# Two-layer fused attention and MLP kernel: products with w_out1 four steps behind the first layer in place of three, and all later work one step later

## What was changed

All lags after the first layer grow by one step. LAG_IN2 also enters HI_BY_ACT, which goes from 21 to 22. The steps of the scores, of `y`, of the output copy and of the activation table move by one as well; NORM_AT, the step at which the attention weights are normalised, and DEPTH stay.

```diff
-    LAG_OUT1, LAG_IN2, LAG_OUT2 = 3, 5, 8
-    STEP_Y, STEP_OUT, STEP_TABLE = 2, 7, 4
+    LAG_OUT1, LAG_IN2, LAG_OUT2 = 4, 6, 9
+    STEP_Y, STEP_OUT, STEP_TABLE = 3, 8, 5
     DEPTH = 4
 
-    S2_AT = ((0, 9),) + tuple((4 * g - 2, 9) for g in range(1, GROUPS))
-    SCORES_AT = ((0, 10),) + tuple((4 * g - 2, 10) for g in range(1, GROUPS))
-    EXP_AT = ((0, 13),) + tuple((4 * g - 2, 14) for g in range(1, GROUPS))
+    S2_AT = ((0, 10),) + tuple((4 * g - 2, 10) for g in range(1, GROUPS))
+    SCORES_AT = ((0, 11),) + tuple((4 * g - 2, 11) for g in range(1, GROUPS))
+    EXP_AT = ((0, 14),) + tuple((4 * g - 2, 15) for g in range(1, GROUPS))
     NORM_AT = ((1, 2),) + tuple((4 * g - 1, 2) for g in range(1, GROUPS))
```

## The program it belongs to

```python
def mab(q, kv):                        # attention with 32 inducing points, C = 128
    s = scale * (q @ kv.transpose(0, 2, 1))
    a = np.exp(s - s.max(-1, keepdims=True))
    a /= a.sum(-1, keepdims=True) + 1e-09
    return a @ kv
h = mab(I, x)                          # x: 12480 tokens x 128
x = mab(x, h)
h1 = x @ w_in1;  y = np.maximum(0.01 * h1, h1) @ w_out1               # 128 -> 2048 -> 128
h2 = y @ w_in2;  out = (h2 * (1 / (1 + np.exp(-1.702 * h2)))) @ w_out2  # 128 -> 2048 -> 128
```

## Where the time went without the edit

| | before |
|---|---|
| time, median of 3 | 952.16 us (952.15 to 953.04) |
| profiled execution, its own time | 952.64 us |
| its span | 950.5 us |
| PE busy | 941.5 us (99%) |
| DVE busy | 744.9 us (78%) |
| ACT busy | 680.2 us (72%) |
| PE in the chain that ended last | 95% |

### One profiled run, no edit

The page is one execution under the profiler, slowest core; times in us unless marked ns, Lnnn a source line. Parts: engine busy times, 40 slices in busy tenths (PEclk is TensorE's granted clock), DMA queues, the critical chain, the costliest instruction groups (busy, mean ns, idle before and its releaser), DMA issues.

```text
span 950.5 us, 12436 instructions
## 1 busy us (share of the span) xinstructions
PE 941.5 (99%) x4508; PEld 767.8 (81%) x4508; DVE 744.9 (78%) x1368; ACT 680.2 (72%) x1315; POOL 24.8 (3%) x43
## 2 busy tenths in 40 slices
PE   8999999999999999999999999999999999999998
PEld 6668788888788888878888878888878888888887
DVE  3679788877779777779777779878788877777774
ACT  4687687776686776777767777777768777768676
POOL 5400000000000000000000000000000000000000
PEclk9999999999999999999999999999999999999999
DMA  9200000000000000000000010000000000100000
GB/s 361 88 1 12 18 6 23 14 10 23 13 11 21 3 22 22 2 23 17 7 22 18 6 23 13 11 22 14 10 23 1 22 23 1 23 21 3 16 12 16
DMA packets 48061, 23.68 MB, mean 25 GB/s; under 512 B 32640, under 2 KB 47488, under 8 KB 47488
## 3 DMA queue, kind: packets, MB, share of 16 engines
q1 hardware_dynamic: 47568, 22.38, 8.4%
q10 hardware_dynamic: 432, 0.51, 0.2%
HBM read 10.60 MB, written 6.39 MB: 18 GB/s over the span
## 4 chain that ended last, share of the span: by engine, by line
PE 95%; ACT 2%; DVE 1%; DMA 1%; issue 0%; SPq 0%; DVEq 0%
PE ps L508 10%; PE ps L528 9%; PE ps L511 9%; PE ps L509 9%; PE ps L532 9%; PE ps L529 9%; PE ps L469 9%; PE ps L467 9%; PE ps L466 9%; PE ps L486 9%; DMA x_t<-x_transposed 1%; PE ps L345 1%; ACT leaky L615 1%; PE ps L430 1%; ACT relu_hi L614 1%; PE ps L355 0%
## 5 line engine op out<-in xcount | busy, mean ns | idle before, releaser
L635 ACT ACTIVATE gelu<-ps 128x512 f32<-128x512 f32 (+1 forms) x400 | 236.2, 591 | 241.0 <-PE ps L532 239.4
L816 DVE TENSOR_TENSOR gelu_lo<-gelu,gelu_hi 128x512 fp32r<-128x512 f32 (+1 forms) x400 | 270.6, 677 | 151.1 <-ACT gelu_hi L636 150.8
L805 DVE TENSOR_TENSOR relu_lo<-leaky,relu_hi 128x512 fp32r<-128x512 f32 (+1 forms) x400 | 271.4, 679 | 19.0 <-ACT leaky L615 6.0
L636 ACT ACTIVATE gelu_hi<-ps 128x512 fp32r<-128x512 f32 (+1 forms) x400 | 234.4, 586 | 0.0
L617 ACT ACTIVATE leaky<-ps 128x512 f32<-128x512 f32 (+1 forms) x379 | 226.8, 598 | 0.0
L803 DVE CAST relu_hi<-leaky 128x512 fp32r<-128x512 f32 (+1 forms) x379 | 155.1, 409 | 10.5 <-ACT leaky L617 10.5
L469 PE MATMUL ps<-relu_lo,w_out_hi 128*128 128x512 f32 (+1 forms) x400 | 155.2, 388 | 1.5 <-DVE relu_lo L805 1.5
L508 PE MATMUL ps<-gelu_hi,w_out_lo 128*128 128x512 f32 (+1 forms) x400 | 155.1, 388 | 0.0
L528 PE MATMUL ps<-y_hi,w_in_lo 128*128 128x512 f32 (+1 forms) x400 | 154.4, 386 | 0.5 <-ACT gelu_hi L636 0.5
L511 PE MATMUL ps<-gelu_lo,w_out_hi 128*128 128x512 f32 (+1 forms) x400 | 154.0, 385 | 0.0
L467 PE MATMUL ps<-relu_hi,w_out_hi 128*128 128x512 f32 (+1 forms) x400 | 153.9, 385 | 0.0
(11 more groups left out here) (112 smaller groups left out, 596.4 us busy)
## 6 DMA issues: line engine op xcount, KB each, us to landing
x_t<-x_transposed SPq DMA_DIRECT2D x5, 960.0 KB, 12.8
a_stack<-hi_t SPq DMA_DIRECT2D x176, 16.0 KB, 1.8
a_stack<-lo_t SPq DMA_DIRECT2D x176, 16.0 KB, 1.8
w_out_sb<-w_out SPq DMA_DIRECT2D x2, 1024.0 KB, 13.5
w_in_sb<-w_in SPq DMA_DIRECT2D x2, 1024.0 KB, 15.1
out_chunks<-out_sb SPq DMA_DIRECT2D x3, 240.0 KB, 2.7
out_chunks<-out_sb SPq DMA_DIRECT2D x3, 224.0 KB, 2.7
out_chunks<-out_sb SPq DMA_DIRECT2D x3, 208.0 KB, 2.7
```

What stands on the lines that cost most here:

```text
L805: nc.vector.tensor_tensor(relu_lo[:, p % DEPTH, 0:w], leaky[:, p % DEPTH, 0:w], relu_hi[:, p % DEPTH, 0:w].bitcast(fp32), ALU.subtract).th ...
L816: nc.vector.tensor_tensor(gelu_lo[:, f % DEPTH, 0:w], gelu[:, f % DEPTH, 0:w], gelu_hi[:, f % DEPTH, 0:w].bitcast(fp32), ALU.subtract).the ...
```

## A guess before measuring

The prediction took TensorE to bound the kernel where the change acts. 952.16 us plus 0.41 for the start's additional step minus 0.2 for waits on relu_lo gave 952.4 us, range 951.6 to 953.4 us.

## Timing with the edit

Slower: a run takes 0.51% more time than it did.

The changed kernel takes 957.49 us (median of 6 runs, 956.44 to 958.78) against 952.2 us for the kernel before beside it: ratio 1.0051, 95% interval 1.0041 to 1.0062. The change costs 5.3 us, and the time lies above the range of 951.6 to 953.4 us.

The account below looks back on a forecast made before the run.

Parts of the forecast that it names:

- An engine that never waits: From 500 to 700 us TensorE's records leave no gap, so a longer lag can't speed it up; no change there.
- what is left is the start and the end of the pipeline: Outside the full stretch, only the pipeline's start (0.41 us cost, 0.2 us gain) and its unchanged drain were counted.
- The additional step in the start: Before w_in2 begins, ScalarE sets the pace; 22 steps in place of 21 cost TensorE 1.31 - 0.90 = 0.41 us.
- The waits on relu_lo: At the products with w_out1, an additional step of slack takes away 0.2 us of the matmuls' own 1.5 us waits.
- The drain: At the pipeline's end, distances between products with w_out1, w_in2 and w_out2 stay as before, so the cost is the same.
- A slower end by the ring: Lag equals the four buffers; VectorE's normalising stalls TensorE 0.9 us in six later chunk groups, 5.4 us; slower: chance 0.05.

## Afterwards

### Why the prediction was wrong, and what the time went into

**The main cause.** The changed kernel loses 5.3 us (ratio 1.0051), and most of it is TensorE waiting for the next chunk's input, `a_stack`. From the first product of chunk 3 to that of chunk 24, the last, it takes 772.36 us against 767.92, 4.44 us more, and 3.55 us of these are waits of the first product of a chunk. SyncE issues, in program order, the stores of a finished output chunk and then the sixteen loads of the next half of `a_stack`. The stores wait for VectorE's output copy, which the change puts one step (2.27 us) later against the first layer, and the loads behind them wait as well. They need 16 x 0.63 = 10.1 us to be issued, at times 11.3 us, and 1.1 to 2.5 us more until the last has landed. In the kernel before they landed 0.4 to 4.7 us ahead of their use. The change takes 2.27 to 2.4 us of this room in most chunks and 1.35 us in every fourth (save the last chunk), which had only 0.4 to 1.5 us: chunks 4, 8 and 12 had 0.47, 0.37 and 1.02 us, and there TensorE now stands for 1.07, 1.03 and 0.46 us. With the loads issued ahead of the stores, and all else of the change kept, the time came back from 957.49 to 953.79 us; the same reordering in the kernel before gave 952.42, no change.

**"An engine that never waits" can't be sped up, so "what is left is the start and the end of the pipeline": the step that failed.** The forecast put the steady part at no cost and gave the moved output copy no term; from chunk 3 to chunk 24 that part lost 4.44 us. That TensorE was never waiting there in the kernel before was read rightly: it ran 1636 matmuls from 130 to 500 us, and its trace shows no wait of theirs. But a full engine can't be sped up and can still be starved. What had to be asked of every other engine was not whether it has idle time (VectorE and ScalarE do) but how long before its use each input arrives. SyncE's queue doesn't appear among the busy engines, and its room of 0.4 us in the tightest chunk was never looked up. That room was smaller than the 1.35 us by which the loads of such a chunk moved.

**The additional step in the start: 0.41 us forecast.** From the first product of the first layer to the first of chunk 3 took 86.10 us before and 84.49 us after, with one step of nine products (9 x 0.227 = 2.04 us) moved behind that point; 84.49 + 2.04 - 86.10 = 0.43 us. ScalarE still makes relu_hi and leaky in 0.642 + 0.649 us a step there, now 22 times. The size agrees with the 0.41 us and ScalarE's pace with the mechanism; but the 0.43 us is the net of all that happens in the start, and no run adds the step alone.

**The waits on relu_lo: 0.2 us forecast as a gain.** The matmuls' own waits fell from 1.5 to 1.0 us, but they lie in the start, whose net the 0.43 us above already holds. No separate gain is seen; the forecast's net for the start, 0.41 - 0.2 = 0.21 us, was 0.2 us too low.

**The drain: no cost forecast.** From the first product of chunk 24 to the last matmul's end took 50.60 us before and 52.65 us after, 2.05 us more, the same nine products that are now done later. No cost, as forecast.

**A slower end by the ring, forecast at about 957.8 us.** The number is near the measured one, the mechanism is not. It had VectorE's work stall the products through four buffers in each of six groups of chunks; all slower ends together were given a chance of 0.05. That it comes so close is luck. The waits for relu_lo fell from 6.5 us to 4.2 us. With only the products with w_out1 at four steps the kernel took 953.5 us, and most of the excess of 1.0 us is a single wait for `y` in the start, 1.0 us at the product, of that variant alone. With only the output copy, scores and exponential one step later, and no lag changed, it took 955.79 us. So it is the place of the copy and of the attention work that costs, not the depth of the ring.

**What VectorE and ScalarE add.** In every fourth chunk VectorE normalises attention weights between its usual work and is busy without a pause up to the output copy, which makes the copy late within its step. That the tightest loads are those of every fourth chunk (0.4 to 1.5 us ahead of use in the kernel before, save for the short last chunk, against 2.7 to 4.7 us in nearly all others) agrees with it. The change also puts ScalarE's exponential for these weights one step later. VectorE stands idle behind it and then begins its unbroken run. Exponential and begin of that run, first before, then after:

```profile
128.57 0.63 ACT L605 ACTIVATE e_early<-e_early 128x512 f32<-128x512 f32 x1
...
132.12 0.69 DVE L816 TENSOR_TENSOR gelu_lo<-gelu,gelu_hi 128x512 fp32r<-128x512 f32 x1 [1.25 <-ACT gelu_hi L636]
```

```profile
129.68 0.63 ACT L605 ACTIVATE e_early<-e_early 128x512 f32<-128x512 f32 x1
...
133.23 0.69 DVE L816 TENSOR_TENSOR gelu_lo<-gelu,gelu_hi 128x512 fp32r<-128x512 f32 x1 [1.25 <-ACT gelu_hi L636]
```

Counted from the first product of chunk 3 (128.92 and 127.76 us) the run begins 5.47 us in with the change and 3.20 us in without it, 2.27 us later. It then holds one step less of VectorE's usual work (relu_hi, relu_lo and gelu_lo, about 1.7 us), so that `lo_t`, the tile that ends the normalising and that these loads read, is done 0.6 us later (24.33 us in, against 23.74). So of the 1.35 us about 0.6 goes with the exponential and 0.76 with the copy and its stores. That is read from the trace; the two weren't tried apart. The reordering takes only the copy's part away and leaves 1.3 us above the kernel before: in its profiled execution 0.4 us lies in the start and 0.38 us from chunk 3 to chunk 24, and for the rest, about 0.5 us, no cause is known.

The stall thins out after 500 us (17 matmuls fewer from 130 to 500 us, 2 from 500 to 900). The loads for chunks 4, 5 and 8 took 11.1 to 11.3 us to issue, those for chunk 12 10.6 us, and TensorE stood; so it did at chunks 5 and 22 (0.84 and 0.15 us), where the last data landed 2.0 and 2.5 us after the last issue, elsewhere 1.1 to 1.2; those for chunks 16 and 20 took 10.1 us and landed 0.07 to 0.08 us ahead of the product. So the shift uses up the room of every fourth chunk, and the time is lost where an issue or a landing is slow besides. Issues were as slow in the kernel before (11.05 and 11.14 us for the loads of chunks 4 and 8) and cost nothing there. Why single issues or landings take longer at times, the runs don't show.

The Trainium skill, "DMA: Bandwidth & Descriptors", section "Anatomy of one DMA — SWDGE (gpsimd) path", says that DMA engines don't wait on semaphores: any such wait happens on the issuing sequencer before dispatch. The section is on DMAs issued by GpSimd; for SyncE's, the traces agree: the copy ended at 151.48 us, the two stores were issued from 151.50, and the loads behind them from 152.88. The Trainium skill, "DMA: Bandwidth & Descriptors", section "Rules for kernel authors", advises to issue a DMA early and wait on its semaphore late; here 3.7 us came back by that (957.49 to 953.79 us).

### What to carry to other kernels

Before moving work by a step in a software pipeline, list every queue that serves two purposes, and read for each transfer in it how long before its use it lands; the smallest of these slacks, not the engines' idle share, is what a shift may use up. Here it was 0.4 us, in a chunk whose sixteen loads took 11.1 us to issue in place of 10.1. A store that waits for a result stands in the way of all loads behind it in the same queue, so loads that are ready earlier go ahead of it (here 957.49 to 953.79 us). An engine without a gap is no proof that a change can't slow the kernel.

### What the runs showed of the hardware

Issuing was most of the time of a set of loads: SyncE started its 16 KB DMAs 0.63 us apart, so sixteen took 10.1 us, while one lands 1.8 us (median) after its issue. Single issues took up to 1.7 us, which made some sets of sixteen take over 11 us.
